# Banded attention and two expert stages on one core: weight loads placed on other attention pairs

## The chip, the cores and the metric

One core of a Trainium2 chip. The metric is the device time of one execution, in microseconds (us), as the median of three runs. The profile is of one execution on the same core.

## The reference

Three stages, all in float32. Attention over 2 batches x 8 heads x 768 positions x 64: each query sees the first `n_sink` keys and a window of `window` keys behind itself. Then a layer of experts over the 1536 tokens of 512: a token with a positive skip score goes to the best of 8 experts. Then a dense MLP with ELU.

```python
scores = scale * np.matmul(q, k.transpose(0, 1, 3, 2))
scores = np.where(keep, scores, -1000000000.0)
a = softmax(scores); attn_out = np.matmul(a, v)
x = attn_out.transpose(0, 2, 1, 3).reshape(B * S, H * D)
...
for e in range(E):
    h = np.maximum(xc[mask] @ w1[e], 0.0)
    y[mask] = gate_w[mask, None] * (h @ w2[e])
out[do_compute] = xc + y
...
h = x @ w_in
g = np.where(h > 0.0, h, np.exp(np.minimum(h, 0.0)) - 1.0)
return g @ w_out
```

(`softmax` stands for the lines that subtract the maximum, take `exp` and divide by the sum.)

## The kernel before

Every engine has a program of its own, written out by hand, and the programs meet in semaphores.

**Attention** goes over 8 pairs of heads (p = 0 to 7 in the code; "pair 5" below is p = 5), 6 tiles of 128 queries each: 48 units, two of which make a group. For each unit PE computes the scores against the band and the sinks (`qk`, L1398), DVE adds the mask and takes the row's extreme (L1028), ACT takes the exponential (L807), PE turns the result (`turn_unit`, L1428), DVE and ACT copy it out of PSUM (L1100, L820), PE multiplies by the values (`pv`, L1462). A group's output is turned once more and multiplied by the gate weights (L1441, L1443). `qk(u + 2)` runs two units ahead, so the first scores of pair p are computed while the last two units of pair p - 1 are still in work. Queries, keys and values of a pair lie in one of two buffers each (`q_pair`, `k_pair`, `v_pair`, index p % 2).

**SP issues the loads**, all in one hardware queue. For p = 2 to 7 it waits until pair p - 2 is finished (`group_done`), which frees the buffers, then issues queries, keys and values of pair p (`load_keys` L561 and L562, `load_values` L565), and then what `load_beside(p)` names. These side loads are for later stages:

- `zero_slots(third)`: zeros written to a third of the experts' slot rows in DRAM (L604; the first also to a spare block, L601). ACT asks for all of them after routing (`zeros_stored`).
- `load_piece(n)`: piece n of the experts' second weights, 128 rows of 4 x 512 floats, into one of three buffers `raw[n % 3]` (L571). For n >= 3 SP first waits until the piece that was there has been split (`lo_a`, `lo_b`). ACT and DVE split each piece in a high and a low part; piece 0 is loaded ahead of p = 2; pieces 0 and 1 are split in quarters beside attention (`hi_quarter` L522, `lo_quarter` L528), the others during the experts.
- `load_up(e)`: the first weights of expert e, two DMAs of the size of a piece (L579).

```python
sp.wait_ge(group_done, 2 * (p - 1) * PG)
load_keys(p)
load_values(p)
load_beside(p)
```

After p = 7 SP stores the attention output, six DMAs of two token tiles each (`store_tokens`, L610), each as soon as its tokens are normalised; the first three belong to the first batch, done since pair 3. POOL's first gather of token rows (L735) waits for these stores and for DVE, which names the rows (L1228).

**Routing** follows attention on DVE and PE, then the **experts** in chunks of 128 rows (up products L1639, down products L1377), with the further pieces and first weights loaded by SP as buffers come free (`load_piece` from piece 5 on, `load_up(e + 2)`), then the **MLP** (L1377, L1714) in four blocks of 384 tokens.

Of the kernel before, what the change touches and what calls it, by code (L numbers as in the profile page):

```python
# [22 lines left out]
def build(nc, q_t, k_s, v_p, n_sink, window, w_skip, w_gate, w1, w2, w_in, w_out, out):  # L23
# [72 lines left out]
    def piece_source(n):  # L96

        if n < NPX:
            e, j = divmod(n, NP)
            return w2[e].rearrange("(t p) d -> p t d", p=P)[:, j * KP:(j + 1) * KP, :]  # L100
        m, down = divmod(n - NPX, 2)
        if not down:
            return w_in.rearrange("(c p) f -> p c f", p=P)[:, :, m * FB:(m + 1) * FB]
        return w_out.rearrange("(t p) d -> p t d", p=P)[:, m * KP:(m + 1) * KP, :]
# [5 lines left out]
    with ExitStack() as ctx:  # L110
# [448 lines left out]
        def _(sp):  # L559
# [7 lines left out]
            def load_piece(n):  # L567
                if n >= RAW:
                    sp.wait_ge(lo_a, n - RAW + 1)
                    sp.wait_ge(lo_b, n - RAW + 1)  # L570
                sp.dma_start(raw[n % RAW][:], piece_source(n)).then_inc(raw_loaded[n % RAW], 16)  # L571

            def load_up(e, done=None):

                if done is not None:

                    sp.wait_ge(up_done, done)
                for j in range(NP):
                    sp.dma_start(up_w[e % 2][j][:], w1[e].rearrange("(c p) f -> p c f", p=P)[:, :, j * FB:(j + 1) * FB]  # L579
                                 ).then_inc(up_loaded[e % 2], 16)  # L580
# [16 lines left out]
            def zero_slots(third):  # L597

                if third == 0:
                    sp.wait_ge(zeros_set, 2)  # L600
                    sp.dma_start(rows_dram[SLOTS + N:, :], zeros[:]).then_inc(tokens_stored, 16)  # L601
                every = rows_dram[0:SLOTS].rearrange("(c p) d -> p c d", p=P)
                first, end = CHUNKS * third // 3, CHUNKS * (third + 1) // 3
                sp.dma_start(every[:, first:end, :],  # L604
                             zeros[:].rearrange("p (o d) -> p o d", o=1).broadcast_to([P, end - first, D])
                             ).then_inc(zeros_stored, 16)
# [4 lines left out]

            def load_beside(p):

                if p < 5:
                    zero_slots(p - 2)
                    if p < 4:
                        load_piece(p - 1)
                elif p < 7:
                    load_piece(p - 2)
                if 4 <= p < 6:  # L620
                    load_up(p - 4)

            fits = is_banded(sp)
            with sp.If(fits > 0):
                for p in range(2, PAIRS):
# [5 lines that stand above are left out]
                for b in range(B):  # L631
                    for m in range(PG):

                        sp.wait_ge(normalised, ((b + 1) * PC - 1) * PG + m + 1)
                        store_tokens(b * QT + 2 * m)
            with sp.Else():
                for p in range(2, PAIRS):
                    load_beside(p)
                sp.wait_ge(x_written, BH * QT + 1)
                for t in range(0, NT, 2):  # L640
                    store_tokens(t)
# [1163 lines left out]
```

## Time and profile before

| | |
|---|---|
| median of 3 runs | 526.26 us (525.8 to 526.95) |
| the profiled execution, own time | 527.65 us |
| its span | 525.8 us |
| busy, share of the span | PE 97%, PEld 85%, DVE 52%, ACT 42%, POOL 10% |
| attention | 0 to 115 us |
| routing, to the first product of the experts | 115 to 129.6 us |
| experts | 129.6 to some 250 us |
| MLP | from there to the end |
| mean granted clock | 0.997 |
| moved by DMA | 72.24 MB, mean 137 GB/s |

PE is TensorE, PEld its weight loads, DVE VectorE, ACT ScalarE, POOL GpSimd, SP SyncE; "SPq" is SP's DMA issuing. A time in a timeline counts from the span's start. The granted clock (PEclk) is the share of TensorE's full 2.4 GHz that the chip's throttle let through. "Idle before" is the time for which an engine had nothing in work before an instruction, with what released it. The landing time of a DMA counts from its issue.

### The profile page before, as it was taken

What the parts mean: (1) busy time and instruction counts of PE and PEld (TensorE: products, weight loads), DVE (VectorE), ACT (ScalarE), POOL (GpSimd) and SP (SyncE); (2) the same over time, 40 slices, a digit from 0 to 9 for tenths busy, and PEclk for the clock granted to TensorE, in tenths of its full rate; (3) what the DMA queues carried; (4) which work ended last, traced back from release to release, by engine and by line L of the source; (5) the groups of instructions that cost most, each with busy time, mean ns of one, the idle gap of its engine ahead of it and who ended that gap; (6) DMA issues with size and microseconds to landing.
All of it is one profiled execution on the core that took longest, in us unless ns stands there. A gap on an engine that the chain in (4) does not pass through costs nothing.

```text
span 525.8 us, 9208 instructions
## 1 busy us (share of the span) xinstructions
PE 511.0 (97%) x3344; PEld 444.6 (85%) x3345; DVE 275.3 (52%) x741; ACT 218.6 (42%) x510; POOL 50.4 (10%) x105
## 2 busy tenths in 40 slices
PE   8999989987999999999999999999999999999997
PEld 3777867864999999999899999989989999999996
DVE  6788858858751555567666343333343333433332
ACT  4788757730441444466444233222242222422222
POOL 6000000001111111111200003100022000010000
PEclk9999989999999999999999999999999999999999
DMA  8399985530496499999520001100002000010001
GB/s 224 103 329 326 379 298 191 189 122 22 154 331 246 153 363 351 355 359 378 153 100 0 1 0 61 60 1 0 1 33 87 1 0 0 0 61 0 1 0 61
DMA packets 40685, 72.24 MB, mean 137 GB/s; under 512 B 4036, under 2 KB 10436, under 8 KB 40644
## 3 DMA queue, kind: packets, MB, share of 16 engines
q1 hardware_dynamic: 35746, 61.35, 33.8%
q0 software_dynamic: 2400, 7.87, 4.5%
q10 hardware_dynamic: 2498, 2.51, 1.4%
q8 instruction: 22, 0.36, 0.3%
q14 instruction: 19, 0.16, 0.1%
HBM read 57.56 MB, written 14.16 MB: 136 GB/s over the span
## 4 chain that ended last, share of the span: by engine, by line
PE 94%; DVE 2%; DMA 1%; issue 1%; ACT 1%; DVEq 0%; SPq 0%; POOL 0%; POOLq 0%
PE ps_out L1714 25%; PE ps_g L1377 25%; PE ps_h L1639 12%; PE ps_y L1377 10%; PE ps_qk L1398 4%; PE ps_turn L1428 4%; PE ps_pv L1462 4%; PE ps_pv L1443 1%; PE ps_pv L1476 1%; DMA k_pair<-in_k 1%; PE ps_pv L1441 1%; PE ps_x L1579 1%; PE ps_pv L1403 1%; PE ps_x L1677 1%; PE ps_turn L1433 1%
## 5 line engine op out<-in xcount | busy, mean ns | idle before, releaser
L1377 PE MATMUL ps_g<-x_hi,w_hi 128*128 128x384 f32 x252 | 85.1, 338 | 0.0
L1377 PE MATMUL ps_g<-x_lo,w_hi 128*128 128x384 f32 x252 | 84.7, 336 | 0.0
L1377 PE MATMUL ps_g<-x_hi,w_lo 128*128 128x384 f32 x252 | 84.6, 336 | 0.0
L1351 DVE TENSOR_SCALAR g_raw<-g_raw 128x384 f32<-128x384 f32 x64 | 23.1, 361 | 117.3 <-ACT g_raw L946 113.3
L946 ACT ACTIVATE g_raw<-ps_g 128x384 f32<-128x384 f32 x64 | 31.5, 492 | 125.6 <-PE ps_g L1377 122.9
L1714 PE MATMUL ps_out<-w_hi,g_hi 128*128 128x512 f32 x192 | 75.4, 393 | 0.2
L1714 PE MATMUL ps_out<-w_hi,g_lo 128*128 128x512 f32 x192 | 75.4, 393 | 0.0
L1714 PE MATMUL ps_out<-w_lo,g_hi 128*128 128x512 f32 x192 | 75.4, 392 | 0.0
L1639 PEld LDWEIGHTS ps_h<-xg_t,up_w 128*128 128x128 f32 x576 | 65.6, 192 | 1.6 <-ACT xg_t L889 0.9
L1639 PE MATMUL ps_h<-xg_t,up_w 128*128 128x128 f32 x576 | 65.9, 275 | 0.7 <-ACT xg_t L889 0.7
L950 ACT ACTIVATE g_hi<-g_raw 128x384 fp32r<-128x384 f32 x64 | 33.7, 527 | 62.2 <-DVE g_raw L1354 62.2
L807 ACT ACTIVATE prob<-prob,low 128x288 f32<-128x288 f32 (+1 forms) x96 | 48.2, 505 | 23.4 <-DVE low L1028 23.3
L1359 DVE TENSOR_TENSOR g_lo<-g_raw,g_hi 128x384 fp32r<-128x384 f32 x64 | 35.8, 559 | 36.1 <-ACT g_hi L950 36.1
L1377 PEld LDWEIGHTS ps_g<-x_hi,w_lo 128*128 128x128 f32 x252 | 47.3, 188 | 2.4
L1377 PEld LDWEIGHTS ps_g<-x_hi,w_hi 128*128 128x128 f32 x252 | 47.3, 188 | 2.3
L1377 PEld LDWEIGHTS ps_g<-x_lo,w_hi 128*128 128x128 f32 x252 | 47.3, 188 | 0.0
L1714 PEld LDWEIGHTS ps_out<-w_hi,g_lo 128*128 128x128 f32 x192 | 36.0, 188 | 8.2
L1714 PEld LDWEIGHTS ps_out<-w_hi,g_hi 128*128 128x128 f32 x192 | 36.0, 188 | 6.4 <-ACT g_hi L950 0.5
L1714 PEld LDWEIGHTS ps_out<-w_lo,g_hi 128*128 128x128 f32 x192 | 36.1, 188 | 5.5
L1028 DVE CUSTOM_DVE_ANT_0 prob<-ps_qk,bias 128x288 f32<-128x288 f32 (+1 forms) x96 | 37.2, 425 | 4.0 <-PE ps_qk L1398 3.4
L1354 DVE SCALAR_TENSOR_TENSOR g_raw<-ps_g,g_raw 128x384 f32<-128x384 f32 x64 | 35.7, 558 | 2.2
L904 ACT ACTIVATE h_hi<-ps_h 128x512 fp32r<-128x512 f32 x18 | 10.8, 597 | 60.9 <-PE ps_h L1639 60.9
(197 smaller groups left out, 731.9 us busy)
## 6 DMA issues: line engine op xcount, KB each, us to landing
raw<-in_moe_w SPq DMA_DIRECT2D x16, 1024.0 KB
up_w<-in_moe_w SPq DMA_DIRECT2D x16, 1024.0 KB, 11.6
raw<-in_moe_w_in SPq DMA_DIRECT2D x4, 1024.0 KB
raw<-in_moe_w_out SPq DMA_DIRECT2D x4, 1024.0 KB
rows<-zeros SPq DMA_DIRECT2D x2, 1792.0 KB, 10.0
v_pair<-in_v SPq DMA_DIRECT2D x8, 384.0 KB, 5.6
rows<-x_tok SPq DMA_DIRECT2D x6, 512.0 KB, 5.4
k_pair<-in_k SPq DMA_DIRECT2D x7, 432.0 KB, 4.6
```

The lines of the kernel that those rows point to most:

```text
L807: act.activation(out_, out_, ACT.Exp, bias=low[:, n % 4:n % 4 + 1], scale=-1.0, accum_out=sums[u // 2 % 4][:, n % 4, :]).then_inc(prob_rea ...
L946: act.activation(g_raw[f % GB][:], ps_g[f % 2][:, 0:TW], ACT.Exp).then_inc(g_exp_done, 1)
L950: act.activation(g_hi[f % GB][:], g_raw[f % GB][:], ACT.Copy).then_inc(g_hi_done, 1)
L1028: dve.tensor_tensor_reduce(out=prob_of(u, h), in0=ps_qk[n % 4][:, 0:w], in1=bias_of(u % QT), scale=-SCALE, scalar=BIG, op0=ALU.add, op1=AL ...
L1351: dve.tensor_scalar(g_raw[f % GB][:], g_raw[f % GB][:], 1.0, 1.0, ALU.min, ALU.subtract).then_inc(g_min_done, 1)
L1354: dve.scalar_tensor_tensor(out=g_raw[f % GB][:], in0=ps_g[f % 2][:, 0:TW], scalar=0.0, in1=g_raw[f % GB][:], op0=ALU.max, op1=ALU.add).the ...
L1359: dve.tensor_tensor(g_lo[f % GB][:], g_raw[f % GB][:], g_hi[f % GB][:], ALU.subtract).then_inc(g_lo_done, 1)
L1377: last = pe.matmul(to, w, x, start=start and m == 0, stop=stop and m == 2)
L1398: pe.matmul(ps_qk[(2 * u + h) % 4][:, 0:w], q_pair[p % 2][rows, i * P:(i + 1) * P], k_pair[p % 2][rows, first:first + w], start=True, stop ...
L1428: last = pe.transpose(ps_turn[h][:, m, :], prob_of(u, h)[:, c:c + P], identity[:])
L1639: last = pe.matmul(ps_h[i][:, f, :], up_w[half][i][:, c, f * P:(f + 1) * P], xg_t[:, c, :], start=(c == 0), stop=(c == DC - 1))
L1714: return pe.matmul(ps_out[i][:], act[f % GB][:, i * P:(i + 1) * P], weight, start=(f == 0 and act is g_hi and weight is high), stop=(f == ...
```

## The change

`load_beside(p)` is rewritten. The side loads before and after, in order of issue behind the pair's own loads:

| p | before | after |
|---|---|---|
| 2 | zeros (first third and spare block), piece 1 | piece 1, zeros |
| 3 | zeros (second third), piece 2 | piece 2, zeros |
| 4 | zeros (last third), first weights of expert 0 | zeros |
| 5 | piece 3, first weights of expert 1 | first weights of expert 0 |
| 6 | piece 4 | first weights of expert 1 |
| 7 | none | pieces 3 and 4 |

```diff
--- before.py
+++ after.py
@@ -611,14 +611,15 @@
 
             def load_beside(p):
 
+                if p < 4:
+                    load_piece(p - 1)
                 if p < 5:
                     zero_slots(p - 2)
-                    if p < 4:
-                        load_piece(p - 1)
                 elif p < 7:
-                    load_piece(p - 2)
-                if 4 <= p < 6:
-                    load_up(p - 4)
+                    load_up(p - 5)
+                else:
+                    load_piece(3)
+                    load_piece(4)
 
             fits = is_banded(sp)
             with sp.If(fits > 0):
```

The lines above it in the file are unchanged, those below it move down by one. Nothing is added or taken away on any engine. What follows is the queue of SP in the branch for banded attention, at p = 2 and p = 3, from the zeros of p = 2 on (names: `rows` is the DRAM block of rows, `in_moe_w` both the experts' first and second weights). Before:

```order
L601 DMA rows<-zeros 128x512
L604 DMA rows<-zeros 128x6x512
L571 DMA raw<-in_moe_w 128x4x512
L561 DMA q_pair<-in_q 128x768
L562 DMA k_pair<-in_k 128x864
L565 DMA v_pair<-in_v 128x6x128
L604 DMA rows<-zeros 128x7x512
L571 DMA raw<-in_moe_w 128x4x512
```

With the change:

```order
L571 DMA raw<-in_moe_w 128x4x512
L601 DMA rows<-zeros 128x512
L604 DMA rows<-zeros 128x6x512
L561 DMA q_pair<-in_q 128x768
L562 DMA k_pair<-in_k 128x864
L565 DMA v_pair<-in_v 128x6x128
L571 DMA raw<-in_moe_w 128x4x512
L604 DMA rows<-zeros 128x7x512
```

The loads of a piece (L571) stand in front of the zeros (L601, L604) and no longer behind them.

The same queue from behind the zeros of p = 4 to pair 7. Before:

```order
L579 DMA up_w<-in_moe_w 128x4x512 x2
L561 DMA q_pair<-in_q 128x768
L562 DMA k_pair<-in_k 128x864
L565 DMA v_pair<-in_v 128x6x128
L571 DMA raw<-in_moe_w 128x4x512
L579 DMA up_w<-in_moe_w 128x4x512 x2
L561 DMA q_pair<-in_q 128x768
L562 DMA k_pair<-in_k 128x864
L565 DMA v_pair<-in_v 128x6x128
L571 DMA raw<-in_moe_w 128x4x512
L561 DMA q_pair<-in_q 128x768
L562 DMA k_pair<-in_k 128x864
```

With the change:

```order
L561 DMA q_pair<-in_q 128x768
L562 DMA k_pair<-in_k 128x864
L565 DMA v_pair<-in_v 128x6x128
L579 DMA up_w<-in_moe_w 128x4x512 x2
L561 DMA q_pair<-in_q 128x768
L562 DMA k_pair<-in_k 128x864
L565 DMA v_pair<-in_v 128x6x128
L579 DMA up_w<-in_moe_w 128x4x512 x2
L561 DMA q_pair<-in_q 128x768
L562 DMA k_pair<-in_k 128x864
L565 DMA v_pair<-in_v 128x6x128
L571 DMA raw<-in_moe_w 128x4x512 x2
```

The first weights (L579) have moved behind the keys and values of pairs 5 and 6, and the two pieces of pairs 5 and 6 behind those of pair 7, just ahead of the token stores (L610).

## Rows read from the trace of the kernel before

**Rows 1.** The page, part 1: busy us, share, instructions.
```profile
PE 511.0 (97%) x3344; PEld 444.6 (85%) x3345; DVE 275.3 (52%) x741; ACT 218.6 (42%) x510; POOL 50.4 (10%) x105
```

**Rows 2.** Waits of PE from 0 to 125: waited for, total, times, longest.
```profile
PE ps_qk L1398 <- DMA k_pair<-in_k: 2.1, 1, 2.1
PE ps_count L1564 <- DVE hot_b L1201: 1.4, 1, 1.4
```

**Rows 3.** Timeline of PE: start, length, what, idle before and its releaser.
```profile
66.35 0.52 PE L1443 MATMUL ps_pv<-wg_heads,xt_sb 128*128 128x18 f32 x4
68.92 1.28 PE L1398 MATMUL ps_qk<-k_pair,q_pair 64*128 64x128 f32 x8 [2.05 <-DMA k_pair<-in_k]
```

**Rows 4.** Windows: length; busy time of PE to POOL; PEclk; DMA share; GB/s.
```profile
36.30:48.87 12.57, 12.28 (x122) 9.88 (x118) 10.84 (x51) 10.18 (x35) 0.66 (x2) 1.00 0.93 324
...
48.87:61.51 12.64, 12.29 (x122) 9.88 (x118) 11.61 (x54) 9.95 (x36) 0.78 (x2) 1.00 0.97 336
...
61.51:66.87 5.36, 5.36 (x53) 4.33 (x49) 4.54 (x23) 4.52 (x17) 0.34 (x2) 1.00 1.04 384
...
68.92:77.43 8.51, 8.51 (x69) 6.71 (x69) 4.76 (x23) 4.36 (x16) 0.00 (x0) 0.80 0.85 312
...
77.43:82.72 5.29, 5.29 (x53) 4.33 (x49) 4.20 (x21) 4.45 (x17) 0.30 (x1) 1.00 0.80 246
...
82.72:89.67 6.95, 6.95 (x70) 5.55 (x69) 5.42 (x26) 4.58 (x17) 0.30 (x1) 1.00 0.39 145
```

**Rows 5.** Windows around the wait, the same columns.
```profile
61.51:69.30 7.79, 5.74 (x59) 4.71 (x57) 5.06 (x25) 4.78 (x17) 0.59 (x2) 1.00 1.06 376
...
69.50:72.50 3.00, 3.00 (x16) 2.15 (x14) 1.73 (x11) 1.26 (x5) 0.00 (x0) 0.50 1.05 386
```

**Rows 6.** Timeline of SP's queue: start, length, DMA issued.
```profile
36.70 0.45 SPq L562 DMA_DIRECT2D k_pair<-in_k  x1
...
49.25 0.51 SPq L562 DMA_DIRECT2D k_pair<-in_k  x1
...
61.89 0.66 SPq L562 DMA_DIRECT2D k_pair<-in_k  x1
...
63.67 4.40 SPq L579 DMA_DIRECT2D up_w<-in_moe_w  x2
...
77.81 0.43 SPq L562 DMA_DIRECT2D k_pair<-in_k  x1
```

**Rows 7.** DMA landing (last number): keys of pairs 3 to 6, last token store.
```profile
k_pair<-in_k SPq DMA_DIRECT2D x1, 432.0 KB, 4.9
...
k_pair<-in_k SPq DMA_DIRECT2D x1, 432.0 KB, 4.4
...
k_pair<-in_k SPq DMA_DIRECT2D x1, 432.0 KB, 7.0
...
k_pair<-in_k SPq DMA_DIRECT2D x1, 432.0 KB, 4.6
...
rows<-x_tok SPq DMA_DIRECT2D x1, 512.0 KB, 3.2
```

**Rows 8.** Timeline of PE: first scores of pairs 3, 4, 6.
```profile
41.92 0.98 PE L1398 MATMUL ps_qk<-k_pair,q_pair 64*128 64x128 f32 x8
...
54.56 0.98 PE L1398 MATMUL ps_qk<-k_pair,q_pair 64*128 64x128 f32 x8
...
82.72 0.98 PE L1398 MATMUL ps_qk<-k_pair,q_pair 64*128 64x128 f32 x8
```

**Rows 9.** Timelines of SP's queue, DVE and POOL at the end of attention.
```profile
107.94 4.45 SPq L610 DMA_DIRECT2D rows<-x_tok  x2
...
115.02 0.37 SPq L610 DMA_DIRECT2D rows<-x_tok  x1
...
122.00 0.16 DVE L1228 TENSOR_SCALAR source_i<-ps_source 128x1 int32<-128x1 f32 x1 [0.71 <-PE ps_source L1589]
...
123.21 1.52 POOL L735 DMA_INDIRECT xg<-rows,source_i  x1 [15.69 <-issue]
```

**Rows 10.** The instructions that read raw: count, ns min/median/max, first and last start.
```profile
L528 DVE TENSOR_TENSOR w_lo<-raw,w_hi x8: 660/674/689, 30.4 to 54.4; 128x512 fp32r<-128x512 f32 x8
```

## The prediction

> **What bounds the kernel now.** I read the page first. PE is busy for 97% of the span [rows 1], so time is won only where PE idles or is clocked down; the question is whether that happens where this change acts. The change touches loads issued by SP during attention (the first 115 us), so the next view is that of the waits of PE in this stretch: one wait on a DMA, 2.1 us, once, for the keys [rows 2]. The timeline of PE places it: after the products of L1443 that start at 66.35, the score products of L1398 start at 68.92, idle before them 2.05 us until the keys have landed [rows 3]. These are the first scores of pair 5 (pairs counted from 0, as p in the code).
>
> The windows show what it costs [rows 4]. I cut the time at the moments when SP issues a pair's queries. The stretch of pair 6 (77.43 to 89.67) takes 5.29 us up to its first scores and 6.95 us behind them. That of pair 5 takes 5.36 us, then the idle 2.05, then 8.51 for the same number of products (69 to 70). In the 8.51 the granted clock is 0.80; finer windows show it at 1.00 until the wait is over and just behind it, and at 0.50 (1.2 instead of 2.4 GHz) from 69.5 to 72.5 [rows 5]. The other stretches of [rows 4] show 1.00. So the late keys cost 2.05 + (8.51 - 6.95 = 1.56) = 3.61 us.
>
> Why they are late is bytes in SP's queue. A pair's q, k and v are 0.39 + 0.44 + 0.39 = 1.23 MB (128 rows of 768, 864 and 768 floats), a piece 1.05, an expert's first weights 2.10, a third of the zeros 1.83. At p = 4 the queue gets 1.23 + 1.83 + 2.10 = 5.16 MB, and the windows show 336 GB/s x 12.64 us = 4.25 MB moved before pair 5's turn [rows 4]. The 0.91 MB left over take 2.4 us at the 384 GB/s of the next window. That is the lateness: pair 5's keys land 7.0 us after their issue, pair 6's, with hardly anything in front, after 4.6 [rows 6, 7].
>
> **The change part by part.**
>
> 1. p = 2 and p = 3: the piece goes in front of the zeros. The bytes stay at 4.11 MB for each. In p = 3 they move at 324 GB/s on average [rows 4], against 384 in the full queue, so the queue has some 2 us of room and is nearly empty when the next keys are issued. Pieces 1 and 2 land earlier; PE has no wait that ends on a piece in this stretch, so that brings 0. The zeros end later by the piece's length and are needed after routing only: 0. What is new is that the keys of pairs 3 and 4 now queue behind stores into memory and no longer behind a load. Their margins are thin: pair 3's keys are issued at 36.70, land after 4.9, at 41.6, and are used at 41.92; pair 4's 49.25 + 4.4 = 53.65 against 54.56 [rows 6 to 8]. I take 0. The low bound is 0 too, since these keys cause no wait now and can give nothing back; the high bound is the nearest late case, pair 5's 3.61 us, for each of two.
>
> 2. p = 4 loses two loads of first weights: 3.06 MB are left, which take 9.5 us even at 324 GB/s, in a stretch of 12.6. Pair 5's keys then meet an empty queue and land as pair 6's do, 4.4 to 4.9 us after the issue at 61.89: 66.3 to 66.8. They are wanted at 66.87 (the end of the busy window [rows 4]). The wait goes, and with it the low clock. What is late next: nothing by a whole microsecond. In pairs 6 and 7 the keys arrive similarly close (77.81 + 4.6 = 82.4, used at 82.72 [rows 8]) and PE runs through. **Gain 3.61 us**; low bound 2.05, if the clock should fall all the same; high bound 3.61 plus 0.4, if pairs 4 and 5 come down to the 12.24 us of pair 6 altogether (12.64 - 12.24; I don't count it, because in the stretch of pair 4 DVE and ACT also split piece 1, DVE until 54.4 [rows 10], and that remains).
>
> 3. p = 5 now gets the first weights of expert 0: 1.23 + 2.10 = 3.33 MB instead of 4.37. At 324 GB/s that is 10.3 us, within 12.3. p = 6 the same with expert 1's (2.28 MB before): the cover is 2 us of queue room for pair 7's keys. Each of the pairs of loads also holds SP, 4.40 us for the two of p = 5 before [rows 6], so from about 63.2 to 67.6, with nothing due on SP before 73.8. The weights are wanted by the first expert, behind 129 us; they are there some 40 us earlier: 0.
>
> 4. p = 7 gets pieces 3 and 4 behind its keys. Their waits (for the low halves of pieces 0 and 1) are met since 54.4 and a single split behind it [rows 10], so SP stands still for the queue alone. Behind them stand the six stores of tokens, on SP and in the queue. The stretch now starts at 89.67 - 3.61 = 86.06. Its 3.33 MB and the first three stores' 1.57 MB are 4.90 MB: 12.8 us at 384 GB/s, 15.1 at 324, so done by 101.2 at the latest. The fourth store waits for its tokens until 107.94 - 3.61 = 104.3 [rows 9]: 0. The last store is issued at 115.02 and lands 3.2 us later, at 118.2; the gather that needs it starts at 123.21, behind the DVE instruction that names its rows at 122.00 [rows 7, 9]. So 4 us of cover, and it moves with the rest. If that cover went, each us of lateness would be one us of time.
>
> 5. Behind routing the program on each queue is as before, and its loads start from semaphores that all come 3.61 us earlier: 0 more, 0 less.
>
> **Sum.** Span 525.8 - 3.61 = 522.2; the profiled execution's own time, 527.65, would become 524.0. Median of the three runs shown: 526.26 - 3.61 = 522.65, so **522.7 us**. The median and that execution differ by 1.4 us, so the profile is of an ordinary run; I subtract from the median.
>
> **One rule against the change.** No key load of this trace follows directly on a store of zeros; the nearest rows are the last token store (512 KB, 3.2 us in an empty queue) and the keys (432 KB, 4.6 us with q in front) [rows 7], which show no surcharge for a store. The Trainium skill, "DMA: Bandwidth & Descriptors", sections "Queues, rings and completion order" and "Anatomy of one DMA", says that a queue's semaphore increment lands only after every earlier write of its DMA engine, and that the confirmation of a write, most of a fixed cost of about 2 us, is longest where the target is HBM. If those 2 us came on top for pairs 3 and 4, an estimate from that page would be waits of 1.7 and 1.1 us, and 522.7 + 2.8 = 525.5 before any loss of clock. The rows decide the sum: all that lies before the keys has ended about when they are issued, so such a confirmation would run beside their own 4.4 to 4.9 us.
>
> **The rivals.**
>
> *A: late keys of pairs 3 and 4 take over the wait (slower).* Mechanism: the zeros, now last, are still being written when these keys are issued; the wait moves forward to L1398 of pairs 3 and 4. For it: margins of 0.3 and 0.9 us, and the new order. Against: same bytes, some 2 us of room. Price: a late case as now is 3.61 us; two of them give 526.26 + 3.61 = 529.9, one of them 526.3; two waits of 1.4 us at full clock 522.65 + 2.8 = 525.5. It is slower from the point where both waits with their low clock exceed 3.6 us together. Chance 0.06, of it 0.03 slower, 0.03 even.
>
> *B: the clock falls anyway.* If the low clock at 69.5 were not the consequence of the 2.05 us of idleness, only these come back: 526.26 - 2.05 = 524.2. For it: PE starts again at 68.92 at full clock and is slowed 0.6 us later. Against: it is the only long idleness of these stretches and the only fall. Chance 0.05.
>
> *C: the gain is given back before the experts.* Pieces 3 and 4 push the token stores until the gather waits for them. For it: the stretch of p = 7 becomes the fullest (4.90 MB). Against: 104.3 - 101.2 leaves 3 us, and the last store has 4 more. Giving back all needs 7 us of lateness: 526.3, no change. Chance 0.03; with everything worse still 0.01 more, slower.
>
> *D: the wait only shrinks.* Pair 5's keys come at 66.8 or just behind. A wait of 0.3 us or so without a fall of the clock: 523.0. That belongs to the forecast's own spread.
>
> **How the numbers follow.** Forecast with D: 0.85, from 521.8 (both pairs at their shortest, with the spread of runs) to 523.4. B 0.05 at 524.2. A 0.06, C 0.04. The range 521.8 to 524.4 takes in the forecast and B and leaves out about 0.1; the prices between 524.4 and 529.9 are not needed for 8 in 10. What can be told from no change here is 0.2%, 1.05 us. Faster: 0.85 + 0.05 + 0.01 (A with small waits) = 0.91; same: 0.03 + 0.03 less that 0.01 = 0.05; slower: 0.04.
>
> **What would show it.** In the profile of the changed kernel: no wait of PE for k_pair over 0.5 us; all stretches between SP's issues of queries from p = 2 on at 12.2 to 12.8 us; granted clock 1.00 from 61 to 78; pair 5's keys 4.4 to 4.9 us after issue; the last products of attention and the gather 3.6 us earlier (about 119.6); the same lengths of the experts and the last stage. Wrong would be a wait at L1398 about 42 or 54 us (A), a clock of 0.50 about 70 us without a wait (B), or a POOL gather that starts more than 1.3 us behind DVE's L1228 (C).

## The result, and the profile after

The changed kernel takes 524.06 us, the median of six runs (523.72 to 525.43), beside 526.61 for before in its six runs (525.73 to 527.93). The ratio is 0.996 with a 95% interval of 0.9942 to 0.9978: a gain of 2.1 us, with 1.2 to 3.1 us as its interval (the two medians themselves differ by 2.55). Forecast were 522.7 us and 3.6 us less. The time lies in the forecast range and the sign is right, but the gain is clearly smaller than the sum said.

The profiled run of the changed kernel took 524.77 us, with a span of 522.9. Two lines of its page, beside [rows 1]: PE's busy time, and the granted clock in 40 slices.

```profile
PE 512.6 (98%) x3344; PEld 444.9 (85%) x3345; DVE 274.9 (53%) x741; ACT 218.4 (42%) x510; POOL 50.0 (10%) x105
...
PEclk9999999998999999999999999999999999999999
```

There is still a dip in the clock, but it shows now in the tenth slice (118 to 131 us) and no longer in pair 5. The gain in attention itself came as forecast. Two of the waits of PE up to 125 us, beside [rows 2]:

```profile
PE ps_count L1565 <- DVE hot_b L1202: 1.4, 1, 1.4
...
PE ps_qk L1399 <- DVE low L1029: 0.4, 1, 0.4
```

No wait on keys is left in that view. The timeline of PE at the first scores of pair 5, beside [rows 3]:

```profile
66.46 0.52 PE L1444 MATMUL ps_pv<-wg_heads,xt_sb 128*128 128x18 f32 x4
...
66.91 0.98 PE L1399 MATMUL ps_qk<-k_pair,q_pair 64*128 64x128 f32 x8
```

The stretches between SP's issues, beside [rows 4] (length; busy time of PE, PEld, DVE, ACT, POOL; granted clock; DMA share; GB/s):

```profile
48.97:61.61 12.64, 12.29 (x122) 9.88 (x118) 11.61 (x54) 9.94 (x36) 0.78 (x2) 1.00 0.76 265
...
61.61:66.97 5.36, 5.36 (x55) 4.40 (x51) 4.53 (x23) 4.51 (x17) 0.34 (x2) 1.00 0.76 229
...
66.97:73.85 6.88, 6.88 (x70) 5.48 (x69) 5.21 (x25) 4.51 (x17) 0.25 (x1) 1.00 0.82 310
...
73.85:79.12 5.27, 5.27 (x53) 4.33 (x49) 4.20 (x21) 4.42 (x17) 0.29 (x1) 1.00 0.74 234
...
79.12:86.09 6.97, 6.97 (x70) 5.55 (x69) 5.41 (x26) 4.59 (x17) 0.29 (x1) 1.00 0.82 302
...
86.09:98.30 12.21, 12.21 (x122) 9.88 (x118) 9.92 (x49) 9.02 (x33) 0.59 (x2) 1.00 0.94 317
```

Pair 5 takes 5.36 + 6.88 us where it took 5.36 + 2.05 + 8.51, at a clock of 1.00, and the queue now moves 229 to 317 GB/s in the last three pairs. The keys of pairs 3, 4 and 5 land like this after their issue (the last number, us), beside 4.9, 4.4 and 7.0 in [rows 7]:

```profile
k_pair<-in_k SPq DMA_DIRECT2D x1, 432.0 KB, 4.4
...
k_pair<-in_k SPq DMA_DIRECT2D x1, 432.0 KB, 4.8
...
k_pair<-in_k SPq DMA_DIRECT2D x1, 432.0 KB, 4.5
```

SP's queue in the last pairs, beside [rows 6]:

```profile
61.99 0.43 SPq L562 DMA_DIRECT2D k_pair<-in_k  x1
...
62.95 2.30 SPq L579 DMA_DIRECT2D up_w<-in_moe_w  x2
...
75.19 1.24 SPq L579 DMA_DIRECT2D up_w<-in_moe_w  x2
...
87.49 1.05 SPq L571 DMA_DIRECT2D raw<-in_moe_w  x2
```

Pair 7's queries are issued at 86.09, against 89.67 before: 3.58 us earlier, forecast 3.61. What follows attention, in the order of [rows 9]: the last token store, DVE's naming of the rows, the gather.

```profile
111.45 0.37 SPq L610 DMA_DIRECT2D rows<-x_tok  x1
...
119.31 0.16 DVE L1229 TENSOR_SCALAR source_i<-ps_source 128x1 int32<-128x1 f32 x1 [1.60 <-PE ps_source L1590]
...
120.52 1.52 POOL L736 DMA_INDIRECT xg<-rows,source_i  x1 [16.59 <-issue]
```

The last store is issued 3.6 us earlier, the naming ends 2.7 us earlier, and so does the gather, still 1.2 us behind the naming: 0.9 us got lost between. DVE waits 1.60 us there for PE, and these two windows show why (same columns; the first of this run, the second of a run of the same kernel, "after_again" below):

```profile
115.20:122.20 7.00, 6.83 (x55) 3.18 (x54) 5.13 (x15) 0.00 (x0) 1.52 (x1) 0.52 0.00 0
```

```profile
115.20:122.20 7.00, 4.96 (x58) 2.42 (x56) 5.95 (x17) 0.00 (x0) 1.28 (x1) 1.00 0.08 25
```

The first run spends nearly all of these 7 us of routing at half clock, the second at full. The experts' first product starts accordingly (PE's timeline, the same two runs):

```profile
126.86 7.41 PE L1640 MATMUL ps_h<-xg_t,up_w 128*128 128x128 f32 x64 [0.69 <-ACT xg_t L890]
```

```profile
125.95 7.41 PE L1640 MATMUL ps_h<-xg_t,up_w 128*128 128x128 f32 x64 [0.69 <-ACT xg_t L890]
```

Counted from the issue of pair 7's queries that is 40.77 us in the one and 39.97 in the other; before it was 129.55 - 89.67 = 39.88. So the profiled run of the changed kernel lost 0.8 to 0.9 us of its 3.58 in routing, to a low clock that the profiled run of before did not have there.

### The profile page after: what moved, and what is told of

Its sections match the earlier page's. It is cut to its first block, busy times and chain, and to the rows that moved or that the text cites. A ratio compares the mean times of both kernels' runs of the same rounds, so it can differ in the third digit from the quotient of the medians.

```text
span 522.9 us, 9208 instructions
## 1 busy us (share of the span) xinstructions
PE 512.6 (98%) x3344; PEld 444.9 (85%) x3345; DVE 274.9 (53%) x741; ACT 218.4 (42%) x510; POOL 50.0 (10%) x105
## 4 chain that ended last, share of the span: by engine, by line
PE 96%; DVE 2%; issue 1%; ACT 1%; DVEq 0%; POOL 0%; POOLq 0%
PE ps_out L1715 25%; PE ps_g L1378 25%; PE ps_h L1640 12%; PE ps_y L1378 10%; PE ps_qk L1399 4%; PE ps_turn L1429 4%; PE ps_pv L1463 4%; PE ps_pv L1444 2%; PE ps_pv L1477 1%; PE ps_pv L1442 1%; PE ps_x L1580 1%; PE ps_pv L1404 1%; PE ps_x L1678 1%; PE ps_turn L1434 1%; PE ps_h L1557 1%
## 6 DMA issues: line engine op xcount, KB each, us to landing
rows<-zeros SPq DMA_DIRECT2D x2, 1792.0 KB, 11.2
```

## The experiments

The kernels ran in three groups, each on one chip and beside runs of before on it. Group 1 is before_again, after_again, bridge_the_wait and relief_only; group 2 is swap_only, fill_routing, both_at_p4 and half_at_p4; group 3 is after_third, relief_again, half_and_fill and bridge_and_fill. Each run lists its mean granted clock, but only a profile shows in which stretch the clock was low. In the profiles of before, 3 to 7 us at half clock at pair 5 go with a mean of 0.997 to 0.994. In those of the changed kernel 7 us at half clock in routing go with 0.992. For a run without a profile the stretch is a guess from its mean and its time.

**before_again** is the kernel before, without any edit.

> The kernel before, unchanged, so that each of its runs shows its own granted clock. Theory (mixture): the late keys of pair 5 always cost 2.05 us of waiting, but the low clock behind them comes only in some runs; then runs with a mean clock below 1.00 (as the profiled one, 527.65 us at 0.997) and runs at 1.00 stand side by side, the latter about 1.6 us lower, near 526.0. Rival (always): every run has a clock near 0.997 and its time differs by less than 0.5 us around one value.

Measured: median 526.07 us (12 runs, 525.04 to 529.55), ratio to its neighbours 0.9991 (0.9977 to 1.0004). With the other runs of before that list a clock there are 76:

| mean granted clock | runs | median, us | lowest to highest |
|---|---|---|---|
| 0.999 and 1.000 | 45 | 525.90 | 524.87 to 527.60 |
| 0.994 to 0.998 | 26 | 527.28 | 525.75 to 529.55 |
| up to 0.993 | 5 | 526.32 | 526.08 to 527.20 |
| all | 76 | 526.45 | 524.87 to 529.55 |

The mixture holds: runs at full clock and runs with a low clock stand side by side, 31 of 76 of the second kind. If the middle row is taken for the falls in pair 5, a third of the runs pay for one. That the keys are late in the others too is likely but not shown, since no run of before at full clock has a profile. The profile taken here is of a run with a low clock, a bad one (529.55 us). Its timeline and its windows at the wait:

```profile
69.37 1.76 PE L1398 MATMUL ps_qk<-k_pair,q_pair 64*128 64x128 f32 x8 [2.50 <-DMA k_pair<-in_k]
```

```profile
68.00:70.00 2.00, 0.63 (x6) 0.63 (x8) 0.00 (x0) 0.00 (x0) 0.00 (x0) 0.68 1.06 370
...
70.00:72.00 2.00, 2.00 (x11) 1.24 (x10) 0.51 (x4) 0.88 (x4) 0.00 (x0) 0.50 1.06 387
...
72.00:74.00 2.00, 2.00 (x15) 1.77 (x16) 1.52 (x8) 0.38 (x1) 0.00 (x0) 0.50 1.06 389
...
74.00:76.00 2.00, 2.00 (x18) 1.67 (x14) 0.24 (x1) 1.66 (x6) 0.00 (x0) 0.61 0.95 349
```

The wait is 2.50 us here, and the clock is low from about 68.7 to 75.5, some 7 us against 3 in [rows 5]. So the wait varies too: in the profiles of four kernels that load as before at p = 4 and 5 (before, before_again, bridge_the_wait, swap_only), pair 5's keys land 7.0, 7.4, 6.7 and 7.1 us after issue.

**after_again** and **after_third** are the changed kernel, without any edit.

> The changed kernel, unchanged. Theory: no run loses time in attention; the runs are of two kinds, clock 1.00 at 523.7 to 524.1 us and clock about 0.992 at 524.8 to 525.4, since the low clock in routing comes in some runs only. Over the median of before the gain is 2.0 to 2.6 us. Rival: the low clock in routing follows from the earlier end of attention in every run, then most runs have a clock of 0.992 and a median near 524.8.

> The changed kernel once more, beside the next kernel, for more runs at full clock. Theory of the swap (zeros in front of the next keys leave pair 3's keys in time, a piece in front makes them late in some runs): runs at full clock stay between 523.7 and 524.3, pair 3's keys land 4.2 to 4.7 us after issue. Rival (the swap is worth nothing): the same spread as the next kernel.

Measured: 524.48 us (7 runs; ratio 0.9962, 0.9946 to 0.9978) and 524.25 us (6 runs; 0.9959, 0.9943 to 0.9974). Of the 19 runs of the changed kernel 11 are at 0.999 or 1.000, median 523.90 (523.70 to 524.59). Eight are under that, median 524.74. At full clock the gain over before is 525.90 - 523.90 = 2.0 us (1.8 in each of groups 1 and 3 alone), about the wait of the rows and no more. Over all runs it is 526.45 - 524.32 = 2.1 us. The share of runs with a low clock is not smaller than in before (8 of 19, against 31 of 76). What became smaller is its price, 0.8 us against 1.4 in the middle row of the table. Theory and rival of after_again are both half met: runs of both kinds stand side by side, but low ones are 8 of 19, and there are milder ones at 0.995 to 0.997 that I had not expected. No profile is of one of these milder runs. The nearest is that of relief_again below, at 0.995, whose clock is low for some 3 us in routing. In after_third one of the four runs at full clock (524.59) lies over the expected 524.3, and pair 3's keys land after 4.6 us, as expected.

**bridge_the_wait** keeps PE at work while the keys are late, in before:

```diff
                 p, i = divmod(u, QT)
+                if u == 5 * QT:
+                    pe.wait_ge(low_ready, 2 * u - 2)
+                    for _ in range(9):
+                        pe.matmul(ps_qk[0][:], ones[:], ..., start=True, stop=True)
```

> Before, with nine bf16 products 128x512 (about 1.9 us, results never read) at the point where PE waits for pair 5's keys. The wait stays, PE is at work in it. Theory (the clock falls because of the idleness): the next stretch of pair 5 takes 6.95 to 7.0 us instead of 8.51, granted clock 1.00 from 61 to 78; the span of the profiled run 524.2 and the median near 526.0, 0.3 to 1 us under before, and 2 us over the change. Rival (the fall has another cause): 8.5 us and a clock of 0.80 there, time as before.

Measured in the profile (PE's timeline, then the windows):

```profile
66.71 2.10 PE L1391 MATMUL ps_qk<-ones 128*128 128x512 bf16 x9
...
68.75 0.98 PE L1403 MATMUL ps_qk<-k_pair,q_pair 64*128 64x128 f32 x8
```

```profile
66.87:68.90 2.03, 2.03 (x11) 0.84 (x11) 0.53 (x2) 0.26 (x1) 0.24 (x1) 1.00 1.10 355
...
68.90:75.69 6.79, 6.79 (x69) 5.39 (x69) 4.76 (x23) 4.25 (x16) 0.00 (x0) 1.00 1.02 372
```

The keys are as late as before, PE has no idle time, the clock stays at 1.00 and the rest of the pair takes 6.79 us instead of 8.51. The span is 524.1. That fits a fall that belongs to the idleness, and speaks against rival B. One profile is no proof, since more than half the runs of before are at full clock anyway. The stronger evidence is the next kernel, in which no run has a low clock, and both_at_p4 below, in which a longer wait gives every run one. The median, however, is 526.52 us (12 runs, ratio 1.0005, 0.9989 to 1.0022), no better than before and 0.5 us over the expectation: six runs are at full clock, median 525.88, one is at 0.997, and five are at 0.992, with 526.57 to 528.91. A mean of 0.992 is that of the falls in routing, but none of the five has a profile, so where the clock fell in them is not shown.

**bridge_and_fill** adds to that 14 dummy products in routing, in the gaps that PE has there. `fill(n)` issues n products that nobody reads; `fill(7)` becomes `fill(13)`, one `fill(4)` becomes `fill(6)`, the next becomes `fill(10)`.

> Before with the nine dummies in the wait for pair 5's keys and the 14 in routing. The keys stay late. Theory (the change is worth the wait alone, 2.05 us, at full clock, and the falls are what scatters the rest): nearly all runs at a clock of 1.00, median 525.8 to 526.2, that is 0.4 to 0.8 us under before and 1.9 to 2.2 us over the changed kernel at full clock. Rival (low clocks remain and have another cause): a third of the runs under 0.998 as in before.

Measured: all 12 runs at 0.999 or 1.000, but a median of 526.55 us (525.59 to 527.98; ratio 1.0005, 0.9993 to 1.0016). Without the dummies 31 of 76 runs had a low clock, with them none of 12, so both stretches with little work of PE are where it fell. But the time still scatters over 2.4 us, with its median 0.35 us above the expected range, and 0.9 us above the ten full-clock runs of before in this group (525.67). So this run does not confirm that a low clock is what holds up the median of before. In its profile (span 524.2) the keys land after 6.4 us, before the nine dummies are through, so there the dummies set the end; where keys are later, the keys do. Half of the expectation failed, the median; the clocks are as expected. Why the median stays high is open.

**relief_only** and **relief_again** are the change without its swap at p = 2 and 3 (diff against the changed kernel):

```diff
                 if p < 5:
                     zero_slots(p - 2)
+                    if p < 4:
+                        load_piece(p - 1)
-                if p < 4:
-                    load_piece(p - 1)
```

> The change without its swap at p = 2 and 3 (zeros stay in front of the piece there). Theory: all of the gain is from p = 4 to 7, so this times as the changed kernel within 0.3 us, 523.7 to 524.3 in runs at full clock, no wait for k_pair. Rival (the order at p = 2 and 3 contributes): over 0.5 us slower than the changed kernel, with a wait of pair 3 or 4.

> The change without its swap once more. Theory of the swap: runs at full clock spread over 523.6 to 525.0 with a median 0.3 to 0.5 us over the changed kernel's, and pair 3's keys land 4.9 us or more after issue, with or without a wait. Rival: median and spread as the changed kernel at full clock.

Measured: 524.50 us (10 runs; ratio 0.9955, 0.9939 to 0.9971) and 524.64 us (8 runs; 0.9965, 0.995 to 0.998). So p = 4 to 7 carry the gain. At full clock the 15 runs have a median of 524.18 (523.59 to 525.26) against 523.90 of the changed kernel's 11. The first profile shows a new small wait, at pair 3 (PE's timeline):

```profile
42.60 0.98 PE L1399 MATMUL ps_qk<-k_pair,q_pair 64*128 64x128 f32 x8 [0.63 <-DMA k_pair<-in_k]
```

Pair 3's keys landed 5.9 us after issue there, with no more than the usual 4.11 MB at p = 2. In the profile of relief_again they land after 4.8 us (4.9 or more was expected) and no wait is seen. Over all profiles pair 3's keys land after 4.9, 4.6, 4.9, 4.7, 5.9, 4.8 and 3.9 us where a piece stands last in the queue before them, and after 4.4, 4.2, 4.6, 4.7, 4.7, 4.3 and 3.9 where the zeros do. For pair 3 that leans towards the swap. Pair 4's keys lean the other way: 4.0 to 5.2 us with the old order (the middle one of seven 4.3), 4.3 to 5.2 with the swap (4.6), without a wait in either. The medians (0.28 us apart) are too close for the runs to settle whether the swap is worth anything.

**swap_only** is before with the swap alone.

> Before with the swap at p = 2 and 3 alone (the piece in front of the zeros), first weights of expert 0 still at p = 4. Theory: the wait for pair 5's keys stays at 2.0 to 2.5 us, no wait for pairs 3 and 4, time as before within 0.3 us. Rival A of the prediction (keys behind stores come late): a wait for k_pair at pair 3 or 4 and a time over before by 0.5 us or more. Third possibility, from the 0.6 us for which pair 3's keys were waited for in the run with the old order: the swap helps pair 3 by a few tenths.

Measured: 527.24 us (12 runs; ratio 1.0006, 0.9989 to 1.0024). In the profile the wait is that of pair 5 and no other:

```profile
PE ps_qk L1398 <- DMA k_pair<-in_k: 2.2, 1, 2.2
```

The median is 0.8 us over that of its neighbours (526.46), where 0.3 was expected; the ratio does not tell it from before. Seven of 12 runs have a low clock (median 527.87); the five at full clock have 525.84, as before. Rival A, a wait for late keys behind stores, is in the profile of neither this nor any other kernel with the swap.

**both_at_p4** makes the suspected cause larger: the first weights of both experts at p = 4, so 3.0 MB left over in the queue instead of 0.91 (diff against before; p = 5 is relieved of its two loads).

```diff
-                if 4 <= p < 6:
-                    load_up(p - 4)
+                if p == 4:
+                    load_up(0)
+                    load_up(1)
```

> Before with the first weights of experts 0 and 1 both at p = 4. The queue then holds 7.26 MB against 4.25 moved by pair 5's turn; 3.0 MB at 384 GB/s are 7.8 us. Theory (lateness is bytes left over in SP's queue): pair 5's keys land 12.4 us after their issue, PE waits 7.3 to 8 us, the low clock follows in every run, time 531.5 to 533.5. Rival (the wait is not set by bytes): a wait under 4 us, time under 529.

Measured: 533.39 us (4 runs, ratio 1.0136, 1.0121 to 1.0151). SP's queue at p = 4, the landing of pair 5's keys, PE's timeline and its windows:

```profile
50.79 8.65 SPq L579 DMA_DIRECT2D up_w<-in_moe_w  x4
```

```profile
k_pair<-in_k SPq DMA_DIRECT2D x1, 432.0 KB, 11.2
```

```profile
74.19 1.76 PE L1399 MATMUL ps_qk<-k_pair,q_pair 64*128 64x128 f32 x8 [7.32 <-DMA k_pair<-in_k]
```

```profile
66.87:74.20 7.33, 0.01 (x2) 0.01 (x2) 0.53 (x2) 0.26 (x1) 0.24 (x1) 0.62 1.07 378
...
74.20:83.26 9.06, 9.06 (x69) 7.18 (x69) 4.76 (x23) 4.36 (x16) 0.00 (x0) 0.75 0.20 72
```

The keys land 11.2 us after an issue that is itself 1.0 us late (62.93 instead of 61.89: SP's issue of the queries takes 1.39 us). Together that is 12.2 against the 12.4 expected, and PE waits 7.32 us. Bytes left over in the queue set the lateness, as the expectation worked it out from them. Here every run has a low clock (0.990 to 0.994). The price, counted from the changed kernel at full clock: 533.39 - 523.90 = 9.5 us for 7.3 us of waiting.

**half_at_p4** is the changed kernel with one of the two DMAs of expert 0's first weights left at p = 4, the other at p = 5 (diff against the changed kernel; `load_half(e, j)` issues the DMA number j of `load_up(e)`).

```diff
                 if p < 5:
                     zero_slots(p - 2)
-                elif p < 7:
-                    load_up(p - 5)
+                    if p == 4:
+                        load_half(0, 0)
+                elif p == 5:
+                    load_half(0, 1)
+                elif p == 6:
+                    load_up(1)
```

> The changed kernel with one of the two DMAs of expert 0's first weights (1.05 MB) left at p = 4, so 4.11 MB there as at p = 2 and 3. Theory: no wait for pair 5's keys over 0.3 us and a time as the changed kernel within 0.3 us; the threshold lies between 4.11 and 5.16 MB. Rival (the even spread itself counts): a wait of 0.5 us or more at pair 5 and 0.5 to 1 us lost.

Measured: 523.74 us (6 runs; ratio 0.996, 0.9947 to 0.9973). The longest waits of PE up to 145 us are two of routing, none is on keys:

```profile
PE ps_source L1619 <- DVE here L1260: 1.5, 1, 1.5
...
PE ps_count L1573 <- DVE hot_b L1210: 1.4, 1, 1.4
```

Pair 5's keys land 4.9 us after issue. 4.11 MB at p = 4 cause no wait here and 5.16 do in before; whether the rest is spread evenly does not matter. (The 0.63 us of relief_only show that 4.11 MB are close to the limit.)

**fill_routing** is the changed kernel with the 14 dummies in routing, **half_and_fill** is half_at_p4 with them.

> The changed kernel with 14 more dummy products in routing (6 ahead of the counts, 2 ahead of the first lists, 6 ahead of the second), about 3 us of PE time in gaps of 1.4, 0.7 and 1.5 us. Theory (the fall in routing is the rest of what the sum missed, and comes from thin work there): no run at 0.992 or 0.993, all at 1.00 or nearly, median 523.8 to 524.1, 0.3 to 0.6 us under the changed kernel. Rival (the fall has another cause, or the dummies get in the way): clocks as spread as in the changed kernel, or a time 0.5 us over it at full clock.

> One half of expert 0's first weights at p = 4, and the 14 more dummy products in routing. Theory: both are free, and routing no longer loses its clock: median 523.7 to 524.0, no run under 0.998, the tightest spread of all kernels here. Rival: no better than the changed kernel's median of this call.

Measured: 523.93 us (5 runs, 523.77 to 525.00; ratio 0.9957, 0.9944 to 0.997) and 523.79 us (6 runs, 523.67 to 525.30; ratio 0.9955, 0.9939 to 0.9972). Not one of the 11 runs is under 0.999. Windows of routing in half_and_fill, columns as above:

```profile
113.00:116.00 3.00, 2.82 (x34) 1.43 (x33) 2.27 (x12) 0.00 (x0) 0.00 (x0) 1.00 0.28 101
...
116.00:119.00 3.00, 2.75 (x35) 1.33 (x33) 2.25 (x7) 0.00 (x0) 0.00 (x0) 1.00 0.00 0
...
119.00:122.00 3.00, 2.66 (x29) 1.45 (x28) 2.76 (x8) 0.00 (x0) 1.52 (x1) 1.00 0.07 10
```

PE is at work for 2.66 to 2.82 us in each 3, at full clock, and the experts' first product comes 39.89 us after pair 7's queries (39.90 in fill_routing). Five of the six runs lie between 523.67 and 523.80. The sixth has 525.30 at full clock. The profile of fill_routing (525.00) is of a run as slow as that: pair 2's queries are issued there at 24.71 instead of 23.5, so 1.2 us are lost before pair 2. The profile of relief_again (525.56) has the same, with 24.74. The clock is full there and no wait on keys is seen, so this loss is another one, and its cause is open. With its sixth run half_and_fill spreads over 1.6 us, so the tightest spread of all kernels, which was expected, did not come. Against the changed kernel (524.25 in the same group) its median is 0.5 us lower, less than these intervals can tell.

## Why the prediction was right and wrong

**The wait and its cause: right.** Leftover bytes in the queue made pair 5's keys late; with 3.06 MB at p = 4 they land after 3.9 to 4.7 us, and the wait for them is gone in all eight profiles of kernels without the two loads at p = 4. The doubled load gave 7.3 us of waiting where 7.3 to 8 were expected.

**The low clock as a consequence of the wait: right for the mechanism, wrong in its size.** The step that failed is in the sum: "I subtract from the median", and before it the sentence that a difference of 1.4 us makes the profile one of an ordinary run. The 3.61 us held 1.56 us of low clock. The runs show a low clock of any kind in 31 of 76 runs of before, and one of the size that the profiles show in pair 5 in 26 of them; the other 45 are at full clock. The profiled execution, 1.4 us above the median, was one of those that paid. So most of these 1.56 us are not in the median and can't be saved there. In numbers: at full clock the two kernels differ by 2.0 us, which is the wait (2.05 in the rows). The low clock lifts the median of before by 526.45 - 525.90 = 0.55 us and that of the changed kernel by 524.32 - 523.90 = 0.42. So the medians split into 2.0 + 0.55 - 0.42 = 2.1 us, in place of 3.61. It is the account that fits best, and it isn't proved: bridge_and_fill has no low clock in any run, and its median is no lower than that of before.

The prediction has the profiled execution's own time too, 527.65 - 3.61 = 524.0, and measured were 524.06. This is the right base for that subtraction, but the closeness is in part luck: the changed kernel at full clock has 523.90, and its own profiled run lost 0.8 to 0.9 us in routing and took 524.77.

**Behind routing "0 more, 0 less": right for the experts, wrong for routing.** Routing itself was taken over at its length of before, at full clock. In 8 of 19 runs of the changed kernel the clock falls somewhere, and the two profiles taken at 0.992 (the first and that of after_third) show it in routing, 0.8 to 0.9 us each. With 14 dummies in this stretch no run has a low clock (11 of 11, and 12 of 12 of bridge_and_fill), so the fall comes from the little work that PE has there. I had looked for the next late wait behind the one removed, not for the next place at which the clock could fall.

**The swap: right as 0 within what can be told.** Rival A did not come: pair 3's keys behind stores land no later than behind a piece, pair 4's by 0.3 us in the middle of seven profiles each. The rule of the Trainium skill that was weighed there (page "DMA: Bandwidth & Descriptors", sections "Queues, rings and completion order" and "Anatomy of one DMA": the confirmation of a write makes up most of a fixed cost of about 2 us) has no such price here: with the swap pair 3's keys land 3.9 to 4.7 us after issue and pair 4's 4.3 to 5.2, without it 3.9 to 5.9 and 4.0 to 5.2.

**Rival B** named 524.2 us, and the measured time is near it. Its arithmetic, the wait alone comes back, is what the median shows, but its mechanism, a low clock in pair 5 in spite of the keys being in time, is in no profile. **Rival C:** the token stores cost nothing. The last is issued at 111.4, nine us ahead of the gather, which follows DVE's naming by the same 1.2 us as before. What was given back there was clock.

**Still open:** what decides which run falls, since the same kernel on the same chip does both. The wait may be shorter in the runs at full clock, and none of them was profiled in before. Open is also the scatter at full clock (2.7 us over 45 runs of before, 0.9 over 11 of the changed kernel). Two things that the profiles show would account for part of it: the lateness of pair 5's keys varies from 1.4 to 2.5 us (they land after 6.4 to 7.4 us), and two runs lost 1.2 us before pair 2.

## What to carry to other kernels

Before a gain from a profile is taken from a median, ask whether the profiled run shows the event in all runs: an event that comes in some runs only (here the clock's fall, with a low clock in 31 of 76) counts in a median for a part of its size, and the whole may be subtracted from the profiled run's own time alone. For loads beside a paced stage add up the bytes of each pace: at 4.1 MB in 12.6 us the next keys were in time but for one wait of 0.6 us, at 5.2 MB they were 2 us late, at 7.3 MB 7. When one thin place of TensorE is removed, look for the next; 14 dummy products in it cost nothing that these runs can tell.

## What was not expected of the hardware

The clock of one kernel was low in some runs and not in others. In the profiles it fell behind a wait of 2.05 us and stayed at 1.2 GHz for 3 us, and in a wait of 2.50 us and stayed there for 7. It also fell without a long wait: in routing, some 2 us behind an idle stretch of 1.4 us, with little work of PE around it (4.96 us in the 7 us of the profile at full clock). With dummies in the wait of pair 5 alone the fall was gone there in the one profile, and five of 12 runs had a mean of 0.992, against 5 of 76 at 0.993 or less in before; no profile shows where their clock fell, or why such runs became more frequent.
